# The mixing stage of an f32 spectral mixer in super-steps of two steps

### Which function is being tuned?

```python
def _attn_ref(x, w_r, w_i, b_r, b_i):            # x: 2 x 3008 x 256, f32
    X = np.fft.rfft(x, axis=1)
    Xr, Xi = X.real, X.imag
    Yr = Xr @ w_r - Xi @ w_i + b_r
    Yi = Xr @ w_i + Xi @ w_r + b_i
    lam = 0.01
    Yr = np.sign(Yr) * np.maximum(np.abs(Yr) - lam, 0.0)
    Yi = np.sign(Yi) * np.maximum(np.abs(Yi) - lam, 0.0)
    return np.fft.irfft(Yr + 1j * Yi, n=x.shape[1], axis=1)

def reference(...):                               # 6016 tokens of 256
    x = _attn_ref(...).reshape(6016, 256)
    h = x @ w_in1                                 # 256 x 2048
    x = (h * np.cos(h)) @ w_out1                  # 2048 x 256
    h = x @ w_in2
    return (h * np.clip(h + 3.0, 0.0, 6.0) / 6.0) @ w_out2
```

### What does the change do?

The 24 steps become 12 super-steps of two. One super-step does `dft2` of both steps (into the two halves of the same two banks), `idft2` of both steps of two super-steps before, then `mix` of both: the first product of both into one bank, the second of each into a bank of its own. The copies of the transforms, the split of `sx`, the take of the first product and the copy of the inverse result each become one instruction of twice the width; the shrinkage stays at one step per instruction, and `z` is kept in `y`. Rounds 8, 9 and 10 of batch 1 come behind the first `dft2` and ahead of the first `mix`, the other five in the first three super-steps. The loads at the start change their order (x of batch 1 ahead of the constants). Ten of 16 weight chunks are loaded and split in the stage instead of eleven, the other six afterwards, and they are loaded when the last `mix` is done. The last inverse transforms come between the first units. In the diff the old lines of the larger functions are left out, since they stand above.

```diff
-F_SPLIT, F_PARTS = 19, ((0, 4), (4, 10), (10, 19), (19, 24))
+F_SPLIT, F_PARTS = 23, ((0, 4), (4, 12), (12, 23), (23, 24))
...
+SUPERS = MIX // 2
+FIRST_ROUNDS, STEP_ROUNDS = (8, 9, 10), {0: (11, 12), 1: (13, 14), 2: (15,)}
+ROUND_BANKS = {8: (4, 5), 9: (6, 7), 10: (2, 3), 11: (4, 5), 12: (6, 7), 13: (4, 5), 14: (2, 6), 15: (2, 6)}
+ROUND_AFTER = {8: 8, 9: 8, 10: 8, 11: 9, 12: 10, 13: 12, 14: 13, 15: 15}
+MIX_AFTER = {0: (11, 13), 1: (15, 15), 2: (16, 16)}
...
-W_ORDER = [*range(3, 11), *range(3), *range(11, NWCH)]
-W_MIXING = 2 * 11
+W_ORDER = [*range(3, 10), *range(3), *range(10, NWCH)]
+MIXED_CH = 10
+W_MIXING = 2 * MIXED_CH
...
+        slots = w, Region(w1_at + (WCOLS + MIXED_CH * WCH) * 4)
+        for i, slot in enumerate(slots):
+            xrh[i] = slot.place(f"xrh{i}", [P, DC, 2, 2, P], f32r)
+            xrl[i] = slot.place(f"xrl{i}", [P, DC, 2, 2, P], f32r)
+            sx[i], sxl[i] = twice(slot, f"sx{i}", [P, DC, 2, P])
+            sxh[i] = slot.place(f"sxh{i}", [P, DC, 2, P], f32r)
...
-            return (2 * (n % 4) if n < ROUNDS else 6) + half
+            return 2 * (n % 4) + half if n < ROUNDS else ROUND_BANKS[n][half]
...
-        PA_BANK, PB_BANK = 2, 3
+        PA_BANK, PB_BANK = 2, (3, 7)
...
             sp.wait_ge(x_in[0][4], 16)
-            sp.dma_start(consts[:, :], cst).then_inc(consts_in, 16)
+            load_x(1, 0)
             sp.wait_ge(x_in[0][5], 16)
             load_f(1)
-            load_x(1, 0)
+            sp.dma_start(consts[:, :], cst).then_inc(consts_in, 16)
+            sp.wait_ge(x_in[1][0], 16)
+            load_x(1, 1)
             sp.wait_ge(f_in[1], 16)
-            load_x(1, 1)
-            sp.wait_ge(x_in[1][0], 16)
+            load_x(1, 2)
+            sp.wait_ge(x_in[1][1], 16)
             load_f(2)
-            sp.wait_ge(x_in[1][1], 16)
-            load_x(1, 2)
-            sp.wait_ge(f_in[2], 16)
+            load_f(3)
+            sp.wait_ge(x_in[1][2], 16)
             load_x(1, 3)
-            load_f(3)
 
...
-            for i in range(MIX):
-                if i >= 2:
-                    write_v(i - 2)
-                if i >= 3:
-                    read_v(i - 3)
-                if i + 4 < NWCH:
-                    load_w1(W_ORDER[i + 4])
+            def write_pair(m):
+                for i in range(2 * m, 2 * m + 2):
+                    write_v(i)
+
+            def read_pair(m):
+                for i in range(2 * m, 2 * m + 2):
+                    read_v(i)
+
+            for m in range(SUPERS):
+                if m >= 2:
+                    write_pair(m - 2)
+                if m >= 3:
+                    read_pair(m - 3)
+                if m + 4 < MIXED_CH:
+                    load_w1(W_ORDER[m + 4])
             def spill(pair):
                 sp.wait_ge(plus_done, 2 * pair + 2)
                 sp.wait_ge(minus_done, 2 * pair + 2)
@@ -481,13 +499,20 @@
                 sp.dma_start(x_spill[:, :, at + first:at + spill_width(pair)],
                              xs[x_slot(pair)][:, :, first:spill_width(pair)]).then_inc(spilled[x_slot(pair)], 16)
 
-            write_v(LAST - 1)
-            read_v(LAST - 2)
-            read_v(LAST - 1)
-            write_v(LAST)
+            read_pair(SUPERS - 3)
+            sp.wait_ge(mixed, MIX)
+            for j in range(MIXED_CH, MIXED_CH + 2):
+                load_w1(j)
+            write_pair(SUPERS - 2)
+            for j in range(MIXED_CH + 2, MIXED_CH + 4):
+                load_w1(j)
+            read_pair(SUPERS - 2)
+            write_pair(SUPERS - 1)
+            for j in range(MIXED_CH + 4, NWCH):
+                load_w1(j)
             for pair in range(2):
                 spill(pair)
-            read_v(LAST)
+            read_pair(SUPERS - 1)
 
...
-                    done = n - 3 if n < ROUNDS else n
+                    done = n - 3 if n < ROUNDS else ROUND_AFTER[n]
...
+            def dft2(m):
+                for i in f_parts(m):
+                    pe.wait_ge(f_in[i], 16)
+                if m >= 1:
+                    pe.wait_ge(sx_ready, m)
+                    pe.wait_ge(xrl_ready, m)
+                for step in range(2):
+                    b, k = mixing(2 * m + step)
+                    for e in range(2):
+                        for part in range(2):
+                            for c in range(DC):
+                                o = (bank[:, c, step * 4 * N2:(step + 1) * 4 * N2]
+                                     .rearrange("p (q e k) -> p e q k", q=2, e=2)[:, e, :, :])
+                                mm = pe.matmul(o, u[c * N2:(c + 1) * N2, b, 2 * k + e, part, :], f_of(2 * k + e, c, part),
+                                               start=(part == 0), stop=(part == 1))
+                                if step == 1 and e == 1 and part == 1:
+                                    mm.then_inc(dft2_done, 1)
+
+            def mix(m):
+                par = m % 2
+                pe.wait_ge(sxh_ready, m + 1)
+                if m >= 1:
+                    pe.wait_ge(pa_taken, m)
                 else:
                     pe.wait_ge(wm_hi, 1)
                     pe.wait_ge(wm_lo, 1)
+                if m in MIX_AFTER:
+                    pe.wait_ge(u_act, MIX_AFTER[m][0])
+                    pe.wait_ge(u_dve, MIX_AFTER[m][0])
+                for step in range(2):
+                    o = bank[:, PA_BANK, step * DIM:(step + 1) * DIM]
+                    for c in range(DC):
+                        pe.matmul(o, sxh[par][:, c, step, :], wh[:, 0, c, :], start=(c == 0), stop=False)
+                        pe.matmul(o, sxh[par][:, c, step, :], wl[:, 0, c, :], start=False, stop=False)
+                    if step == 0:
+                        pe.wait_ge(sxl_ready, m + 1)
+                    for c in range(DC):
+                        mm = pe.matmul(o, sxl[par][:, c, step, :], wh[:, 0, c, :], start=False, stop=(c == DC - 1))
                 mm.then_inc(pa_done, 1)
+                pe.wait_ge(xrh_ready, m + 1)
+                pe.wait_ge(xrl_ready, m + 1)
+                if m == 0:
                     pe.wait_ge(wm_hi, 2)
                     pe.wait_ge(wm_lo, 2)
                     pe.wait_ge(wm_sum_lo, 1)
+                for step in range(2):
+                    if m >= 1:
+                        pe.wait_ge(z_ready, 2 * m - 1 + step)
+                    if m in MIX_AFTER and step == 1:
+                        pe.wait_ge(u_act, MIX_AFTER[m][1])
+                        pe.wait_ge(u_dve, MIX_AFTER[m][1])
+                    for part, w, q in ((0, 2, 1), (1, 1, 0)):
+                        o = bank[:, PB_BANK[step], part * DIM:(part + 1) * DIM]
+                        for c in range(DC):
+                            pe.matmul(o, xrh[par][:, c, step, q, :], wh[:, w, c, :], start=(c == 0), stop=False)
+                            pe.matmul(o, xrh[par][:, c, step, q, :], wl[:, w, c, :], start=False, stop=False)
+                        for c in range(DC):
+                            mm = pe.matmul(o, xrl[par][:, c, step, q, :], wh[:, w, c, :], start=False,
+                                           stop=(c == DC - 1))
+                    mm.then_inc(mixed, 1)
+
+            def idft2(m):
+                if m == 0:
                     pe.wait_ge(rt_ready, 1)
+                pe.wait_ge(it_ready, 2 * m + 2)
+                pe.wait_ge(ysh_ready, 2 * m + 2)
+                pe.wait_ge(ysl_ready, 2 * m + 2)
+                if m >= 1:
+                    pe.wait_ge(v_ready, m)
+                for step in range(2):
+                    i = 2 * m + step
+                    for n, hl in enumerate((0, 1, 0)):
+                        for part, table in enumerate((rt, it[i % 4])):
+                            for e in range(2):
+                                rows = slice(e * N2, (e + 1) * N2)
+                                data = y_of(y_lo, i) if n == 2 else ysh[i % 4]
+                                mm = pe.matmul(bank[:, 4 + e, step * DIM:(step + 1) * DIM], table[rows, hl, :],
+                                               data[rows, part, :], start=(n == 0 and part == 0),
+                                               stop=(n == 2 and part == 1))
+                                if n == 2 and part == 1:
+                                    mm.then_inc(idft2_done, 1)
 
...
             dft2(0)
-            for i in range(MIX):
-                if i + 1 == KP:
+            for n in FIRST_ROUNDS:
+                dft1(n)
+            for m in range(SUPERS):
+                if m + 1 == SUPERS // 2:
                     pe.wait_ge(u_act, 2 * ROUNDS)
                     pe.wait_ge(u_dve, 2 * ROUNDS)
-                if i + 1 < MIX:
-                    dft2(i + 1)
-                if i >= 2:
-                    idft2(i - 2)
-                if 1 <= i <= ROUNDS:
-                    dft1(ROUNDS + i - 1)
-                mix(i)
-            idft2(LAST - 1)
+                if m + 1 < SUPERS:
+                    dft2(m + 1)
```

(153 more changed lines are left out.)

98 lines of the change are left out of this document (25 added, 73 removed).

### What did one profiled run look like?

One profiled execution on the slowest core, in us unless ns is written; L12 is line 12 of the kernel. 1 busy time (PEld: TensorE's weight loads), 2 busy tenths in 40 slices (PEclk: granted clock), 3 DMA queues, 4 the chain that ended last, 5 costly groups with the idle time before them and its releaser, 6 DMA issues.

```text
span 1133.3 us, 19018 instructions
## 1 busy us (share of the span) xinstructions
PE 1120.1 (99%) x6694; PEld 956.3 (84%) x6694; DVE 791.5 (70%) x1129; ACT 856.0 (76%) x1472; POOL 772.1 (68%) x646
## 2 busy tenths in 40 slices
PE   6999999999999999999999999999999999999998
PEld 6999999888888888888888888888888888888898
DVE  2678857788888888888888877755555555555544
ACT  2567767779888888889898988677667677677664
POOL 1456687867868768668678999857558558557454
PEclk6999999999999999999999999999999999999999
DMA  8754454010020020010121210100200200200100
GB/s 279 258 161 142 139 203 163 14 57 1 1 75 1 1 75 1 10 66 1 38 70 43 93 57 1 45 31 1 75 1 1 75 1 1 71 1 1 38 1 33
DMA packets 34837, 65.79 MB, mean 58 GB/s; under 512 B 3224, under 2 KB 13720, under 8 KB 34504
## 3 DMA queue, kind: packets, MB, share of 16 engines
q1 hardware_dynamic: 34600, 64.56, 16.9%
q10 hardware_dynamic: 144, 0.02, 0.0%
HBM read 40.20 MB, written 24.48 MB: 57 GB/s over the span
## 4 chain that ended last, share of the span: by engine, by line
PE 95%; DMA 3%; DVE 1%; SPq 0%; ACT 0%; POOL 0%; issue 0%; DVEq 0%
PE banks L765 42%; PE banks L743 37%; PE banks L701 3%; PE banks L721 3%; DMA xt<-in_x 2%; PE banks L605 2%; PE banks L672 2%; PE banks L658 1%; PE banks L637 1%; PE banks L638 1%; PE banks L640 1%; PE banks L620 1%; DMA w<-in_w_ff 1%; PE banks L587 1%; PE banks L624 0%; PE banks L621 0%
## 5 line engine op out<-in xcount | busy, mean ns | idle before, releaser
L1653 POOL TENSOR_TENSOR gb_lo<-gb,gbh 128x512 fp32r<-128x512 f32 (+1 forms) x352 | 467.1, 1338 | 262.2 <-ACT gbh L1139 259.5
L1139 ACT ACTIVATE gbh<-gb 128x512 fp32r<-128x512 f32 (+1 forms) x352 | 218.7, 621 | 72.0 <-DVE gb L1389 59.0
L765 PE MATMUL banks<-gb_lo,w1h 128*128 128x512 f32 (+1 forms) x704 | 272.4, 387 | 0.0
L765 PE MATMUL banks<-gbh,w_lo 128*128 128x512 f32 (+1 forms) x704 | 272.4, 387 | 0.0
L765 PE MATMUL banks<-gbh,w1h 128*128 128x512 f32 (+1 forms) x704 | 272.4, 387 | 0.0
L1389 DVE SCALAR_TENSOR_TENSOR gb<-gb,banks 128x512 f32<-128x512 f32 (+1 forms) x144 | 96.8, 672 | 134.6 <-ACT gb L1132 134.6
L765 PEld LDWEIGHTS banks<-gbh,w_lo 128*128 128x128 f32 x704 | 132.2, 188 | 25.9
L765 PEld LDWEIGHTS banks<-gb_lo,w1h 128*128 128x128 f32 x704 | 132.2, 188 | 25.9
L765 PEld LDWEIGHTS banks<-gbh,w1h 128*128 128x128 f32 x704 | 132.2, 188 | 25.8
L1126 ACT ACTIVATE gb<-gb,half_pi 128x512 f32<-128x512 f32 x160 | 115.2, 720 | 33.8 <-DVE gb L1376 33.1
L743 PE MATMUL banks<-th,sh 128*128 128x512 f32 (+1 forms) x352 | 136.4, 388 | 0.0
(11 more groups left out here) (136 smaller groups left out, 2114.3 us busy)
## 6 DMA issues: line engine op xcount, KB each, us to landing
t<-x_spill SPq DMA_DIRECT2D x20, 512.0 KB, 4.8
w<-in_w_ff SPq DMA_DIRECT2D x32, 256.0 KB, 3.8
v<-y_spill SPq DMA_DIRECT2D x24, 260.0 KB
xt<-in_x SPq DMA_DIRECT2D x6, 1024.0 KB, 7.5
y_spill<-y SPq DMA_DIRECT2D x24, 256.0 KB, 2.1
x_spill<-yt SPq DMA_DIRECT2D x10, 512.0 KB, 3.5
out_y<-yt SPq DMA_DIRECT2D x10, 512.0 KB, 3.5
x_spill<-xs SPq DMA_DIRECT2D x10, 470.0 KB, 3.7
```

Of the source, the lines that this page charges most:

```text
L765: mm = pe.matmul(bank[:, y_bank(tile) + c, 0:w], wt[:, at:at + P], a[:, 0:w], start=(p == 0 and e == 0 and n == 0), stop=(p == PAIRS - 1 a ...
L1139: act.activation(gbh[n % RING_H][:, 0:w], gb[n % RING_G][:, 0:w], ACT.Copy).then_inc(b_gh, 1)
L1653: pool.tensor_tensor(gbl[n % RING_G][:, 0:w], gb[n % RING_G][:, 0:w], gbh[n % RING_H][:, 0:w].bitcast(fp32), ALU.subtract).then_inc(b_gl, 1)
```

### How long did it take before?

| | |
|---|---|
| median of 3 runs | 1136.13 us (1135.9 to 1138.26) |
| profiled execution, its time | 1135.18 us |
| its span | 1133.3 us |
| PE busy | 1120.1 us (99%) |
| DVE / ACT / POOL busy | 791.5 (70%) / 856.0 (76%) / 772.1 us (68%) |
| chain that ended last | PE 95%, DMA 3%, DVE 1% |
| PE busy 0 to 20 / 20 to 40 / 40 to 60 us | 15.19 / 15.98 / 19.32 us |
| PE busy 130 to 140 / 140 to 150 us | 9.52 / 9.88 us |
| granted clock 0 to 20 / 20 to 40 / 40 to 60 us | 0.72 / 0.68 / 1.00 |

### What was expected?

TensorE was taken to bound the kernel where the change acts. Steady part -4, start -1.5 and end +0.5 summed to -5 us, giving a forecast of 1131.0 us, range 1126.8 to 1135.0 us.

### What happened to the run time?

Change in run time: +0.52%.

| | before | the change |
|---|---|---|
| median | 1136.42 us (9 runs, 1134.27 to 1140.93) | 1142.65 us (9 runs, 1139.94 to 1145.71) |
| ratio to before | | 1.0052, 95% interval 1.0038 to 1.0067 |
| profiled execution, its time and its span | 1135.18 us, 1133.3 us | 1142.0 us, 1140.2 us |

The change made the kernel 6.2 us slower. First the page of the change: the busy share in 40 slices, of which the first six are the stage and its ends (a slice is 28.5 us).

What follows compares the result with a forecast made beforehand.

Steps and rivals of the forecast that it cites:

- The steady part: Steady mixing stage: half of about four product hand-offs a step go, 0.35 to 0.4 us a super-step, about 4 us saved.
- The start: Start of the stage: step 1's transforms and batch 1 rounds fill the 2.19 us wait for step 0's copies; 1.5 us saved.
- The step that failed: Start of the stage: rounds of batch 1 drawn forward, priced at 1.08 us each at full clock.
- The wait for x: Start of the stage: rounds 10 and 12 come early and probably wait one to two microseconds for their x.
- The end: End of the stage: longer chain behind the last product, six weight loads beside the last DRAM round trip; 0.5 us lost.
- The other side: End and start: last pair's trip queues behind weight loads, batch 1 waits some 4 us; about 1139 us, slower chance 0.11.

### Why was the prediction wrong?

Forecast were 5 us less; measured were 6.2 us more. The main cause is the end of the mixing stage: there TensorE waits 4.9 us for the last results to come back from DRAM and then runs four units at half clock in 6.20 us instead of 3.56 us. With the six late weight loads moved behind the last read (and their high and low parts made later) the kernel took 1137.8 us instead of 1142.7 us, with a wait of 1.1 us, and with the reads also issued in their own super-step 1137.1 us, with no wait left.

The account by the two profiled executions is: steady part 3.6 us gained, start 2.1 us lost, end 7.5 us lost, together 6.0 of the 6.1 us. The forecast had 4 us and 1.5 us gained and 0.5 us lost.

- **The steady part: right, at its size.** Fewer hand-offs between kinds of products were to save 0.35 to 0.4 us a super-step, about 4 us over ten or eleven. Two steps took 8.29 us before and a super-step takes 7.90 us: 0.4 us, over the nine super-steps behind the start some 3.6 us. The count of ten or eleven was too high, since the first ones belong to the start. The places are not quite those of the forecast, which had about four like boundaries a step: by the starts of the products, some 0.18 us each is saved in `mix` and in `idft2` (each with the hand-off behind it) and only 0.02 us in `dft2`.
- **The start: wrong in sign.** 1.5 us were to be saved. At the start of the fourth super-step (64.76 us) the change has done 2.8 us more work than the kernel before had at the start of its seventh step (59.89 us): three more rounds and one more `dft2`, less two inverse transforms. It got there 4.9 us later, so the start lost about 2.1 us. The step that failed priced the rounds at 1.08 us, their price at full clock; they ran at half clock (192 products in 5.44 us, of which three rounds at full clock take 3.2). The wait for x, set at one to two microseconds in the sum, was 0.3 to 3.3 us in the profiled executions of the changed order. Left out of the sum was the wait for the copies of the round just before the first products of super-step 1 (1.44 us), and in the change's profiled execution another 1.4 us at half clock lie behind it (some 15 products at 0.21 instead of 0.12 us). With the loads behind the last read and the reads issued earlier (1137.1 us), two rounds ahead instead of three and rounds 14 and 15 in banks of their own took 2.3 us off (1134.8 us), and thinning the rounds out over four super-steps another 2.1 us (1132.8 us). How much of that is the clock and how much the waits was not separated.
- **The end: the step that failed most.** The prediction put 0.5 us against "a longer chain behind the last product and six weight loads beside the last round trip through DRAM", with no working for it. It measured 7.5 us: 4.9 us of wait and 2.6 us of half clock. The term named the loads and left out what stands ahead of the last results in the one queue: four reads, two loads, two writes, two more loads and two reads between 133.5 and 146.0 us. The last write landed 5.9 us after its issue, the last reads 6.4 us after theirs; before, a write of one step took 2.1 us (median). DMA was 97% busy from 150 to 158 us. The half clock behind the wait stood in no term.
- **The other side was named, too low in chance.** The sentence on the opposite outcome had this mechanism, with a wait of 4 us and 1139 us. The wait was 4.9 us; missing was the half clock behind it. A chance of 0.11 for slower was too small for a tail of which the sum timed no transfer.

Two rivals were tried on the kernel before. With its last five chunks loaded late it took 1136.0 us, with two steps to a trip 1136.3 us, with both 1136.8 us, against 1136.1 us. So neither the late loads nor the doubled trips are the cause alone, nor the two together in the old order. In the change they meet two steps more of results still under way when the last `mix` ends, and a TensorE that arrives 1.5 us earlier. That the loads are a part that has to be there is shown; which of those two makes them matter was not run, and stays open. Issuing only the last read ahead of two loads and two stores gave 1142.1 us, and issuing all reads one super-step earlier with the loads in place 1143.1 us: neither helps measurably while the loads stand ahead of the last two writes. With 2.1 us of other products put into the wait the kernel took 1139.8 us and waited 2.1 us; this fits a TensorE that waits for the trip alone, but the gain in time is not clear of the spread.

The Trainium skill, DMA: Bandwidth & Descriptors, section on queues, rings and completion order, says that on each DMA engine the descriptors of one issuing engine are taken in the order of the ring. The trace agrees as far as it goes: the write issued at 137.77 us, behind four reads and two loads, landed 6.4 us later, and with the loads moved away the same write behind the same four reads landed in 4.2 us. It would also fit a mere sharing of the DMA engines, which were 81% busy from 138 to 144 us in the change and 49% with the loads moved; no run separates the two.

### What carries over to other kernels?

Where a stage ends with a trip through memory, write down everything that its queue holds between the last product and the first use, with bytes and landing times, before a load is moved there; a load without a deadline belongs behind the transfer that has one. Work that is drawn forward into the start is to be priced at the clock that the start has, and with the arrival of its data and the copy that frees its bank. Merging steps paid what its hand-offs promised (0.4 us a super-step) and is worth keeping, but only once both its ends are laid out again: the same change with its reads issued one super-step earlier, its loads behind the last read, two rounds in other banks and the rounds thinned out ran at 1132.8 us, 0.33% faster than the kernel before.

### What did the hardware show that was not expected?

A long wait of TensorE cost more than its length. In the change the granted clock was 0.62 from 158 to 164 us behind a wait of 4.9 us, so that it was paid with 7.5 us. In all five profiled executions with a wait of 3.8 to 5.4 us there, the four units behind it took 5.5 to 6.7 us, against 3.8 us behind a wait of 1.1 us and 3.6 us in the kernel before. Behind a short wait it is not so regular: of the seven profiled executions that wait 1.44 us for the copies of a round, between 49 and 56 us, three have products at half pace behind the wait, for 3 to 4 us, and four run on at full pace.

The start is not the same in every execution. The first 32 transform products took 3.6 to 3.8 us in all profiled executions with super-steps, against 2.06 us at full clock. In one execution the rounds at 38 us ran at full clock (128 products in 2.16 us), in another, with the same order up to there, at half clock (3.84 us). The single times of the change spread over 5.8 us. Medians of six to twelve executions do not tell kernels 2 us apart in every case, and one profile does not show which half clock belongs to the kernel and which to the execution: the profiled execution was the slowest of six and of seven in two of the kernels, and the fastest of eleven in another.
